# Where the first expert's weights are loaded and split, and where two norms stand: one reordering of a fused attention and mixture-of-experts kernel

## What was changed

It has three places. In batch 0, before the slots: `norm(0)` stands between the two products of `early_q`, with parts of `join(1)` and `join(2)` moved around it; `norm(2)` goes from slot 2 to slot 1, ACT's `squares_of(2)` from slot 1 to slot 0, `finish(1, 3)` from before the slots into slot 0, and the second half of k's first stack is issued by ACT (heads 0, 1) and SP (heads 2, 3). In the last batch: the four w1 loads are no longer interleaved with `stack_k` but issued after the last stack, SP's wait for the first expert moves with them, the high and low splits go to later slots (ACT's w1 splits wait in slot 7 in place of slot 5), `scale_x` goes from ACT to DVE, and the low parts of w2 that POOL made (four) are made by DVE. In step 1 of the experts, `x_high` and `x_low` stand ahead of the w1 splits. A `wait_sorted` is added in a branch that this input does not take.

```diff
-        EARLY_W1_HI = {5: (0, 1, 2), 6: (3, 4, 5), 7: (6, 7)}
-        EARLY_W2_HI = {9: (0, 1), 10: (2, 3, 4)}
-        EARLY_X = {7: (0,), 8: (1, 2), 9: (3,)}
-        EARLY_W1_LO = {6: (0, 1), 8: (4, 5), 9: (7,)}
-        EARLY_W2_LO = {10: (1, 2)}
-        BETWEEN_W1_LO = {7: 2, 8: 3, 9: 6}
-        BETWEEN_W2_LO = {10: 0, 11: 3}
+        EARLY_W1_HI = {7: (0, 1, 2, 3), 8: (4, 5, 6, 7)}
+        EARLY_W2_HI = {9: (0, 1, 2), 10: (3, 4, 5), 11: (6,)}
+        EARLY_X = {8: (0, 1), 9: (2, 3)}
+        BETWEEN_W1_LO = {8: 0, 9: 3, 10: 6}
+        EARLY_W1_LO = {8: (1, 2), 9: (4, 5), 10: (7,)}
+        BETWEEN_W2_LO = {11: 2}
+        EARLY_W2_LO = {10: (0, 1), 11: (3, 4)}
...
             sp.wait_ge(kt_ready, 1)
-            stack_k(0, 0, None, ((1, norms),))
+            stack_k(sp, 0, 0, ((1, norms),), range(HU // 2, HU))
...
-                if b == B - 1:
-                    sp.wait_ge(R.first_ready, 1)
-                    e = sp.value_load(...)
-                    row = sp.value_load(...)
                 sp.wait_ge(kt_ready, 2 * b + 2)
-                stack_k(b, 1, e)
+                stack_k(sp, b, 1)
...
+            sp.wait_ge(R.first_ready, 1)
+            e = sp.value_load(...)
+            row = sp.value_load(...)
             sp.wait_ge(qs_in[1], B * (DMA * n_qs))
+            for i in range(HU):
+                load_w1(e, i)
             for i in range(HU // 2):
                 load_w2(e, i)
...
-            for k in range(2):
-                squares_of(k)
-                log(k)
-                exp(k)
+            squares_of(0)
+            log(0)
+            exp(0)
+            act.wait_ge(kt_ready, 1)
+            stack_k(act, 0, 0, ((1, norms),), range(HU // 2))
+            squares_of(1)
+            log(1)
+            exp(1)
...
-                if b == 0 and slot == 1:
+                if b == 0 and slot == 0:
                     squares_of(2)
...
-                    if slot == 5:
+                    if slot == 7:
                         act.wait_ge(W.w1_first, HU * DMA)
...
-                if 1 <= f <= 3:
-                    split_w2_hi(nc, L, f + 4, W.w2_hi_ready)
+                if f == 0:
+                    split_w2_hi(nc, L, KF - 1, W.w2_hi_ready)
...
-            for f in range(4, KF):
-                pool.wait_ge(W.w2_hi_ready, f + 1)
-                nc.gpsimd.tensor_tensor(L.w2_lo[:, f], L.stage2[:, f], L.w2_hi[:, f].bitcast(F32),
-                                        ALU.subtract).then_inc(W.w2_lo_ready, 1)
...
-            early_q()
+            early_q(RE)
+            join(1, 0)
             norm(0)
-            for step in range(3):
-                join(1, step)
+            early_q(IM)
+            join(1, 1)
             for step in range(5):
                 finish(0, step)
+            join(1, 2)
+            join(2, 0)
             norm(1)
-            join(2, 0)
-            for step in range(4):
+            join(2, 1)
+            for step in range(3):
                 finish(1, step)
-            join(2, 1)
+            join(2, 2)
...
                 if slot == 0:
+                    if b == 0:
+                        finish(now, 3)
                     finish(now, 4)
...
-                    if slot == 0:
-                        join(first, 2)
+                    if slot == 1:
+                        norm(first)
                     elif slot == 2:
-                        norm(first)
                         join(second, 0)
...
+                    for q in EARLY_X.get(slot, ()):
+                        dve.wait_ge(W.x_loaded[q], DMA)
+                        nc.vector.tensor_scalar(L.x_in[:, q, 0:DM], L.x_in[:, q, 0:DM], L.x_in[:, q, DM + 1:DM + 2], None,
+                                                ALU.mult).then_inc(W.x_scaled, 1)
...
             V.place(B)
+            for f in (5, 6):
+                split_w2_lo(nc, dve, L, f, W.w2_hi_ready, f + 1, W.w2_lo_ready)
+            first_low(2)
             V.table_blocks()
-            first_low(2)
+            split_w2_lo(nc, dve, L, KF - 1, W.w2_hi_ready, KF, W.w2_lo_ready)
+            first_low(3)
             V.table_steps()
-            first_low(3)
...
-                w1_highs(w1_in, j, w1_hi_ready)
+                if j > 1:
+                    w1_highs(w1_in, j, w1_hi_ready)
                 for k in range(KD):
                     x_high(nc, act, L, W, bank_xT[k][:, :], j, k)
+                if j == 1:
+                    w1_highs(w1_in, j, w1_hi_ready)
```

More of the change, by code:

```diff
@@ L674, in landed, with stack_k @@
             return 2 * DMA if b == B - 1 else DMA
+        def stack_k(sp, b, m, planes=((0, seeds), (1, norms)), heads=range(HU)):
+            for i in heads:
+                for d, n, g, lane in pieces(HU * m + i):
+                    for c, plane_of in planes:
+                        rows = slice(c * D + d, c * D + d + n)
+                        sp.dma_start(ks[m][rows, i], plane_of[b][lane:lane + n, g * NCH:(g + 1) * NCH].rearrange(
+                            "p c t -> p (c t)")).then_inc(ks_in[m], DMA)
         def sync(sp):
@@ L692, in load_q @@
                              ).then_inc(q_loaded, DMA)
[L694 to L702, removed]
             def load_w1(e, i):
@@ L729, in sync @@
             sp.wait_ge(k_half_ready, 1)
-            stack_k(0, 0, None, ((0, seeds),))
+            stack_k(sp, 0, 0, ((0, seeds),))
             sp.wait_ge(kt_ready, 1)
-            stack_k(0, 0, None, ((1, norms),))
-            e = None
+            stack_k(sp, 0, 0, ((1, norms),), range(HU // 2, HU))
             for b in range(B):
@@ L758, in sync @@
                     sp.wait_ge(kt_ready, 2 * b + 3)
-                    stack_k(b + 1, 0)
+                    stack_k(sp, b + 1, 0)
                     load_v(b + 1, 0)
@@ L763, in sync @@
                     stack_q(sp, b + 1, 0)
+            sp.wait_ge(R.first_ready, 1)
+            e = sp.value_load(L.table[0:1, L.FIRST:L.FIRST + 1], min_val=0, max_val=E - 1)
+            row = sp.value_load(L.table[0:1, L.ROW0:L.ROW0 + 1], min_val=0, max_val=E * N - BLOCK)
             sp.wait_ge(qs_in[1], B * (DMA * n_qs))
+            for i in range(HU):
+                load_w1(e, i)
             for i in range(HU // 2):
@@ L885, in prepare @@
                         split_w1_hi(nc, L, L.stage1, f, W.w1_hi_ready)
-                    for q in EARLY_X.get(slot, ()):
-                        scale_x(nc, act, L, W, 0, q)
                     if slot == 9:
@@ L1084, in finish, with early_q @@
                                             ALU.mult).then_inc(qt_ready, 1)
-            def early_q():
+            def early_q(x):
                 dve.wait_ge(q_loaded, DMA)
-                for x in (RE, IM):
-                    out = L.early_q[:, x].rearrange("p g (c t) -> p (g c) t", t=PITCH)[:, :, 0:CH]
-                    nc.vector.tensor_tensor(out, plane(x, 0)[:, parts[0]], q_in[:, parts[0]], ALU.mult).then_inc(q_early_ready, 1)
+                out = L.early_q[:, x].rearrange("p g (c t) -> p (g c) t", t=PITCH)[:, :, 0:CH]
+                nc.vector.tensor_tensor(out, plane(x, 0)[:, parts[0]], q_in[:, parts[0]], ALU.mult).then_inc(q_early_ready, 1)
             for step in range(3):
                 join(0, step)
-            early_q()
+            early_q(RE)
+            join(1, 0)
             norm(0)
-            for step in range(3):
-                join(1, step)
+            early_q(IM)
+            join(1, 1)
             for step in range(5):
                 finish(0, step)
+            join(1, 2)
+            join(2, 0)
             norm(1)
-            join(2, 0)
-            for step in range(4):
+            join(2, 1)
+            for step in range(3):
                 finish(1, step)
-            join(2, 1)
+            join(2, 2)
             def prepare(b, slot):
@@ L1551, in vector @@
                 V.table_store()
+                wait_sorted(dve, L, A)
         def tensor(pe):
@@ L1776, in step @@
                 at = dve.value_load(table[0:1, L.OFF + j - 1:L.OFF + j], min_val=0, max_val=N)
-                w1_lows(j, w1_hi_ready, w1_lo_ready)
+                if j > 1:
+                    w1_lows(j, w1_hi_ready, w1_lo_ready)
                 keep(j - 1, at, 0)
```

2 lines of the change are left out of this document (removed).

## What the kernel has to compute

```python
scale = minimum(mag, 0.999) / (mag + 1e-6)          # mag = sqrt(a_re^2 + a_im^2)
for t in range(S):                                  # q, k, v: 4 batches, 8 heads, S = 768, D = 48
    S_re, S_im = ar * S_re - ai * S_im + kv, ar * S_im + ai * S_re
    y[:, :, t] = einsum('bhd,bhde->bhe', q[:, :, t], S_re)
x = y as 3072 rows of 384
logits = x @ w_gate + modality_bias[modality_id]    # 8 experts, argmax and softmax weight
out[mask_e] = gate_w * (relu(x[mask_e] @ w1[e]) @ w2[e])        # w1 384x1024, w2 1024x384
result = ((out @ m1) * (out @ m2) @ w3) @ w_out
```

## The kernel as it stood

| what | value |
|---|---|
| median of 3 timed runs | 962.17 us (960.88 to 964.29) |
| time of the profiled execution | 957.92 us |
| its span, first to last instruction | 956.1 us |
| TensorE clock granted, mean | 0.957 |
| busy: PE / DVE / ACT / POOL | 797.7 / 511.0 / 345.5 / 132.2 us |

### One profiled run, no edit

One profiled execution on the slowest core, in us unless ns is written; L12 is line 12 of the kernel. 1 busy time (PEld: TensorE's weight loads), 2 busy tenths in 40 slices (PEclk: granted clock), 3 DMA queues, 4 the chain that ended last, 5 costly groups with the idle time before them and its releaser, 6 DMA issues.

```text
span 956.1 us, 11978 instructions
## 1 busy us (share of the span) xinstructions
PE 797.7 (83%) x4598; PEld 662.9 (69%) x4598; DVE 511.0 (53%) x972; ACT 345.5 (36%) x688; POOL 132.2 (14%) x131
## 2 busy tenths in 40 slices
PE   0049700689999989899999999999999999999995
PEld 0024400378888878777888888878989888888985
DVE  4999999989899755836454454452112120202010
ACT  6922102254555326324454344352222232213120
POOL 0201100000000322400000000002323232323231
PEclk9999955799999989989999999999999999999998
DMA  9971211546666675144523523323000000000000
GB/s 381 378 268 50 81 51 41 142 126 177 173 176 175 176 220 172 51 117 151 165 66 100 166 85 94 121 70 133 16 17 17 17 9 25 7 28 1 34 0 34
DMA packets 49014, 102.95 MB, mean 108 GB/s; under 512 B 12080, under 2 KB 31792, under 8 KB 46640
## 3 DMA queue, kind: packets, MB, share of 16 engines
q1 hardware_dynamic: 43312, 83.11, 28.0%
q0 software_dynamic: 5632, 18.94, 5.5%
HBM read 64.06 MB, written 18.95 MB: 87 GB/s over the span
## 4 chain that ended last, share of the span: by engine, by line
PE 70%; DVE 19%; ACT 3%; DMA 3%; issue 2%; SPq 2%; another core or an unknown queue 1%; POOL 0%; DVEq 0%
PE moe_bank L515 18%; PE moe_bank L516 17%; PE moe_bank L517 17%; PE bank L1290 4%; DVE rows L1010 3%; PE bank L1324 3%; DVE rows L1011 3%; PE bank L1340 2%; DVE gates L1013 2%; PE bank L1256 2%; DVE gates L986 2%; DVE gates L1014 2%; PE bank L1344 1%; DMA gates<-a_im 1%; PE bank L1296 1%
## 5 line engine op out<-in xcount | busy, mean ns | idle before, releaser
L1827 DVE TENSOR_TENSOR u_sb<-x_in,moe_bank 128x512 f32<-128x512 f32 x48 | 33.0, 688 | 229.3 <-PE moe_bank L517 229.3
L1690 POOL TENSOR_TENSOR hid_lo<-u_sb,hid_hi 128x512 fp32r<-128x512 f32 x48 | 62.4, 1299 | 386.8 <-ACT hid_hi L1736 386.8
L515 PE MATMUL moe_bank<-xT_hi,w_hi 128*128 128x512 f32 x288 | 113.8, 395 | 1.5 <-DVE xT_lo L485 1.5
L516 PE MATMUL moe_bank<-xT_lo,w_hi 128*128 128x512 f32 x288 | 114.2, 396 | 0.0
L517 PE MATMUL moe_bank<-xT_hi,w_lo 128*128 128x512 f32 x288 | 113.5, 394 | 0.0
L1269 PE MATMUL bank<-early_w_out,early_w3T 128*128 128x384 f32 x128 | 45.1, 508 | 64.5 <-DMA early_w_out<-w_out 61.1
L1269 PEld LDWEIGHTS bank<-early_w_out,early_w3T 128*128 128x128 f32 x128 | 24.7, 197 | 84.3 <-issue 62.9
L1751 ACT COPY x_in<-moe_bank 128x512 f32<-128x512 f32 x48 | 28.2, 587 | 146.9 <-PE moe_bank L517 146.9
L515 PE MATMUL moe_bank<-hid_hi,w_hi 128*128 128x512 f32 x168 | 66.8, 397 | 2.8 <-DVE hid_lo L510 1.7
L517 PE MATMUL moe_bank<-hid_hi,w_lo 128*128 128x512 f32 x168 | 65.9, 392 | 0.0
L516 PE MATMUL moe_bank<-hid_lo,w_hi 128*128 128x512 f32 x168 | 65.9, 392 | 0.0
(11 more groups left out here) (196 smaller groups left out, 1708.4 us busy)
## 6 DMA issues: line engine op xcount, KB each, us to landing
stage<-w SPq DMA_DIRECT2D x12, 1536.0 KB, 8.9
ks<-mags SPq DMA_DIRECT2D x48, 144.0 KB, 3.0
x_sorted<-early_zero POOLq DMA_DIRECT2D x8, 772.0 KB, 20.3
qs<-gates SPq DMA_DIRECT2D x40, 146.2 KB, 2.7
x_in<-x_sorted SPq DMA_DIRECT2D x28, 193.0 KB, 3.7
gates<-a_re SPq DMA_DIRECT2D x4, 1170.0 KB, 12.3
gates<-a_im SPq DMA_DIRECT2D x4, 1170.0 KB, 14.7
spare<-k SPq DMA_DIRECT2D x4, 1152.0 KB, 5.5
```

Source lines behind the costliest of these rows:

```text
L515: nc.tensor.matmul(out, l_hi, r_hi, start=first, stop=False)
L516: nc.tensor.matmul(out, l_hi, r_lo, start=False, stop=False)
L1690: nc.gpsimd.tensor_tensor(hid_lo[:, f], u_sb[:, f % 2], hid_hi[:, f].bitcast(F32), ALU.subtract).then_inc(u_lo_ready, 1)
L1827: nc.vector.tensor_tensor(u_sb[:, f % 2], a_sb[:, f % 2], bank_b[f % 2][:, :], ALU.mult).then_inc(u_ready, 1)
```

## Measured

Change in run time: -1.5%.

The changed kernel takes 948.42 us (median of 4 runs, 944.87 to 950.14) against 962.24 for the kernel before, timed with it (4 runs, 960.88 to 964.29): ratio 0.985, 95% interval 0.9813 to 0.9887, 13.8 us less. The profiled execution took 949.95 us, so against the profiled one of before (957.92) only 8.0 of the 13.8 are in the two traces.

The account below looks back on a forecast made before the run. PE's expert matmuls bound the kernel from about 440 us; ahead of them DVE bounds batch 0, and waits cost time in the last batch and tail. -2.4 - 4.6 + 0.5 - 6.6 = -13.1 on 962.17 gives 949.1 us, range 944 to 956.

Parts of the forecast that it names:

- part 2: Last batch, weights loaded behind the stacks: -4.6 us, bounds 0 to 5.8, with +0.5 for POOL's third scatter.
- part 3: After slot 11 and in step 1: -6.6 us, bounds 1.5 to 8, from an earlier table and fewer PE waits.
- Part 1: Batch 0, new order before and in the slots: -2.4 us, bounds 0.65 to 2.9.
- So 6.9 us are lost here: Last batch, slot 3's to slot 7's scores: 24.21 us against 17.30 the batch before; a 2.3 us hole stays, giving 4.6.
- rival A: Last batch: the hole stays, from scatter and stacks alone, with the lower clock; part 2 gives 0, 953.7 us; chance 0.17.
- Rival B: Slots 7 and 8: ACT waits for w1 or DVE for x, 3 us, and the clock falls; +5.8, 954.9 us; chance 0.14.
- D's crawl: Slot 8: x and w2 crawl behind the queue, DVE waits for x, kernel slower; 3 us more gives 965; chance 0.04.
- The third scatter against w2 (+0.5): Last batch: POOL's third scatter now runs against the rest of w2; +0.5 us, between 0 and another hole of 2.5.
- With the same 1.02 us of issue: After slot 11: with that issue time unchanged, PE starts the outputs at 412.4, 5.1 us earlier.
- waits of 1.50 left the clock alone: After slot 11: two PE waits of 1.5 us in sum replace one of 4.02, and such waits do not lower the clock.
- Rival C: After slot 11: POOL does not cause the 4.12 us operation; part 3 gives 1.5 or less, 954.2 us; chance 0.07.
- The 4.2 us carried: Whole kernel: the timed median lies 4.2 us above the profiled run, and this difference was carried into the forecast of 949.1.

Follow-up runs that it names:

- before_again: The kernel before, unchanged, run again with a second profile: 961.7 us (median of 12), ratio 0.9998.
- part1_only: The kernel before with only the edits of batch 0 (new order, k's first stack split over two queues): 959.63 us, ratio 0.9983.
- part3_only: The kernel before with only DVE making w2's lows 4 to 7 in the tail, and x_high and x_low ahead of step 1's w1 splits: 958.64 us, ratio 0.9961.
- w1_after_k: The kernel before with the w1 loads behind k's stack instead of between its pieces, still ahead of v and q: 962.09 us, ratio 1.0001.
- part2_only: The kernel before with only the last batch's edits (loads behind the stacks, later splits and scalings; POOL keeps three w2 lows): 950.87 us, ratio 0.9873.
- pool_one: The changed kernel with POOL making one of w2's lows, low 7: 946.25 us, ratio 0.9828.
- after_again: The changed kernel, unchanged, run again with a second profile: 946.26 us (median of 5), ratio 0.9832.
- x_last: The changed kernel with w1's splits ahead of x_high and x_low again in step 1: 948.59 us, ratio 0.9838.
- pool_back: The changed kernel with w2's lows 5, 6 and 7 made by POOL again: 948.62 us, ratio 0.9844.
- w1_no_wait: The changed kernel with the four w1 loads issued ahead of SP's wait for q's last stack: 945.68 us, ratio 0.9836.
- one_queue: The changed kernel with all of k's first stack issued by SP: 945.87 us, ratio 0.9832.

## Afterwards

### Why the prediction held

The forecast (949.1) met the time (948.42), and that it met it so closely is luck: alone, part 2 gives some 8 us more than its term and part 3 some 3 less, and the whole gave less than the parts do alone. The direction and the places of the gain were right; the sizes of the two large terms and the cause of part 2 were not.

**Part 1, -2.4: right within its bounds.** The start of `finish(0, 0)` was met to 0.1 us, and the stage gives 1.5 to 3.0 us in the traces; in the time 1.6. The split over two queues was put at 0, and no trace shows a wait that it could remove. What was missed is the clock: 175.00 and 10.13 were read as fixed, but the dummy matmuls take 8.68 to 10.13 us whatever the order, and behind PE's 1.21 us wait, which the new order cuts to about 0.2 (the one ahead of it grows from 0.56 to 1.13), the clock fell in three of five executions; with the new order it fell in one of eight. The shown trace of before is one where it held, with the longest dummies.

**Part 2, -4.6 + 0.5: right in sign, wrong in cause and size.** "So 6.9 us are lost here" was read from one execution, in which a pause that the trace cannot name stood in slot 4, and the step that a hole of 2.3 to 2.5 us stays, from scatter, stacks and v, followed from it. Neither is general. None of the eight traces with the new load order has such a hole, so rival A is out; and 324.21's 2.50 us cost nothing even before, since the slots around it keep their 4.27 us:

```profile
321.74 1.16 PE L1290 MATMUL bank<-qs,ks 96*128 96x128 f32 x8
326.01 1.16 PE L1290 MATMUL bank<-qs,ks 96*128 96x128 f32 x8
```

What before usually loses is PE's wait of 5.9 to 7.3 us in slot 6 for q's stack behind w1 (before_again, part1_only, part3_only, w1_after_k), with half clock after it. I had computed when q's stack is in after the change (354, so 351.6 with part 1; it came at 353.83), and never asked whether it was late before. Slots 4 to 7 lose 25 to 28 us less 16.3, that is 9 to 11.5, not 6.9. Against before_again the part alone gives 11.5 there and loses 1.2 in slots 8 and 9. Another 1.1 at batch 1's start is not its doing, since it edits nothing ahead of it: before_again's clock fell in batch 0 and part2_only's did not. Together 11.3 us, the difference of the two spans; in the time it is 12.2.

**Rival B came true in part.** w1 landed at 362.9 where 361.1 was forecast, against a margin of 0.3, and ACT stood 2.80 us, priced at 3. In the shown trace the pause was followed by half clock, and slots 8 and 9 lost 6.7 us (B's price: 5.8). In the seven other traces of the new load order ACT waited 0.82 to 2.43 us, slots 8 and 9 lost 0.4 to 2.0 and the clock held. So B's wait is there in every trace, the clock's fall in one of eight; that one also has PE's longest pause, 2.51 us against 2.14 at most, so the pause and chance are not told apart. DVE's scalings cost nothing, as forecast (0.74 us for two), and x was not late; D's crawl did not appear. The third scatter against w2 (+0.5) shows no pause of its own in the shown trace; in the seven others ACT waits 0.2 to 2.0 us for w2 in slot 9 or 10, and the worst of them (pool_one) lengthens a slot by 0.3. The forecast's 424.1 for step 1's first product was missed by 5.4 us in the shown trace (429.49), which the 6.7 us of slots 8 and 9 more than account for.

**Part 3, -6.6: mechanism right, size too large.** By its terms, counted from slot 11's scores: the table is stored 4.6 us earlier (410.01 - 380.80 against 417.12 - 383.31; forecast 4.5), but the outputs start only 3.5 us earlier (forecast 5.1). The failing step is "With the same 1.02 us of issue": PE has no more work then, and waits 2.11 us for the last `hid_lo`, which DVE makes right behind the table's last cast. The 1.02 was of one execution, in which PE was still late from its half clock; in before_again the same wait is 2.09, and against that trace table and outputs both move by 3.4. That "waits of 1.50 left the clock alone" does not hold as a rule either: in batch 0 it fell behind waits of 1.21, and behind the wait ahead of the outputs (1.8 to 2.3 us in the eight traces with the new tail) it fell in five. The reordering in step 1 gave 1.1 to 1.7 us where the clock held (forecast 1.5), and 0.3 in after_again against x_last, where it fell in both. In all 5.3 in the shown trace, 4.4 in part3_only, 3.8 in the time.

Rival C, that POOL is not the cause, is refuted by pool_one and pool_back. The words on the rule needed a correction, though. The Trainium skill (SBUF — State Buffer, Who interferes with whom) lets whoever issues first keep the port pair for one instruction. Here DVE's operation starts ahead of POOL's by 0.18 and 0.66 us, yet ends behind the last of one, three or four of them, so that it is held about 1 us for each. The traces agree with the page that the two engines hold each other up, and not on which of them is held and for how long.

**The 4.2 us carried.** I added the difference between the median and the shown execution as if it stayed. It did not: before_again spends 4.7 us more than the shown trace in slots 4 to 7, for a wait that the change takes away. So about half of the 8 us by which part 2 was short is this carry. Of the other half, 2.3 is the hole that was expected to stay and 0.5 the third scatter; the remainder lies within the interval. The parts were put at 2.4 + 4.1 + 6.6 = 13.1 us; alone they measure 1.6 + 12.2 + 3.8 = 17.6, and the whole gave 13.8 and 16.2. The late w1 costs part2_only 1.2 us in slots 8 and 9, the changed kernel's two traces 6.7 and 2.0, which points the same way; the intervals (3 us or more each) do not settle the difference.

No tested version beats the changed kernel by more than its interval.

### What to carry to other kernels

One profiled execution shows one way of losing time. Where the median of the timed runs lies 4 us off the profiled one, look at a second execution before pricing a pause, and price the stretch (slot to slot) and not the row. In a queue with bulk and urgent transfers it is the order that counts: moving w1 out from between k's pieces but leaving it ahead of q gave nothing, moving it behind q, with the splits in later slots, gave nearly everything. And GpSimd elementwise work in reach of a chain of short VectorE operations holds one of them until the last of it is done.

### What the runs showed of the hardware

- A stack of ten transfers behind 1.5 MB of weights landed at the same time whether its issue began at 347.03 or 352.16 (362.4 and 362.5): a piece took 8.2 or 4.9 us.
- A 128x64 or 128x14 VectorE operation of 0.2 us took 1.29, 3.2 to 3.7 and 4.12 us beside one, three and four GpSimd subtractions of 1 us each.
- After the same PE wait of 1.21 us in batch 0 the granted clock fell to 0.50 for some 6 us in three executions and stayed at 1.00 in two. In the changed kernel a PE pause of 2.51 us was followed by 9 us at 0.50, one of 2.14 us by none; with what followed they cost 6.7 and 2.0 us.
- The eight dummy matmuls ahead of slot 0 took 8.68 to 10.13 us, since the clock rose from 0.50 to 1.00 at different moments inside them.
- The rest of the program, which no edit touches, took 516.3 to 518.8 us. The four executions over 518 (w1_no_wait, one_queue, pool_back, x_last) each have some 3 us at 0.50 between 615 and 622; in the nine others the clock holds there. So single executions can't show a difference of 1 or 2 us.
